# Fused attention and two feed-forward layers on one core: the turn of the row factors, the order of the output steps, the places of the weight splits and the queues of the last stores are changed

## Chip, cores and metric

The kernel runs on one core of one Trainium2 chip. The metric is the device time in microseconds (us) of one execution; the figure given for a kernel is the median over its runs.

## What is computed

```python
def _attn_ref(q, k, v, M_prev, z_prev, beta):          # B, H, S, D = 4, 8, 576, 64
    scores = scale * q @ k.T                           # causal, softmax over the row
    local = a @ v
    q_p = phi(q)                                       # phi(x) = max(x, 0) + exp(min(x, 0))
    mem_out = (q_p @ M_prev) / (q_p . z_prev + 1e-06)
    g = sigmoid(beta)                                  # one per head
    return g * mem_out + (1 - g) * local
x = attn_out as [2304, 512]
h = x @ w_in;   g = where(h >= 1, h, where(h <= -1, 0, (h + 1)**2 / 4));  x = g @ w_out
h = x @ w_in2;  g = maximum(0.01 * h, h);                                 out = g @ w_out2
```

The weights are 512 x 2048 and 2048 x 512 in float32.

## The kernel before

**Slots.** The 32 heads are worked in 16 pairs. Each pair makes two slots, one for its first 320 queries (`part` 0) and one for its last 256 (`part` 1), so there are 32 slots. A slot n has scores on TensorE (PE), row maxima with the mask on VectorE (DVE, `row_max`, L929 to L935), exponentials on ScalarE (ACT, `exps`), the memory product, and row sums and memory norms, which DVE turns into factors (`factors`, L969 to L983). One slot later the probabilities are transposed and multiplied by the values; two slots later the sum is scaled by the factors (`scale_memory` and `finish`), which gives x, and x is cut into a high part (ACT) and a low part (DVE) by `split_slot`. Every product of the feed-forward layers is three matmuls: high by high, high by low, low by high.

**Factors.** After `factors` has 16 numbers for each of 128 rows in `rnr`, four DVE instructions turn its 32x32 blocks into `rt` (32 rows of 128). SyncE (SP) sends the memory norms (`send_norms`, L373) and the first six rows of `rt` (`send_sums`, L379) to DRAM, and in the next slot reads them back, spread over the rows of each head (`spread_factors`, L389), into `bc`. Each `factors` waits until the transfers of the slot before have landed.

**Order of the work.** All orders are written out by hand. The first six slots (`OPENING`) run alone, each engine through its own `opening(n)`. From then on the program goes in ticks g, eight to a slot (k = g % 8), and each engine does its piece of the slot and its piece of the feed-forward work in each tick. The first layer begins with `hidden(0)` in the sixth opening slot, when the x of four slots is cut (`x_lo` at 4). A unit U is two blocks of 128 hidden columns for one group of tokens: `hidden` is two ticks of 12 matmuls, then ACT and DVE apply the function, ACT makes the high part `Gh`, GpSimd (POOL) the low part `Gl`, and `output` is two ticks of 6 matmuls (12 matmuls of 512 columns in all). `output` waits for `g_lo`, the semaphore of `Gl`, at its start. There are nine groups of 256 tokens in layer one and four groups of 512 and one of 256 in layer two.

**Weight splits.** The first layer's weights are also cut in two. ACT makes the high part and POOL (`w_in`, `wa_lo`) or DVE (`w_out`, `wb_lo`) the low part. Two dictionaries of ticks, `FIRST_AT` and `SECOND_AT`, say in which tick a block of 128 is cut; the first blocks are cut in the opening (`split_first(u)` and `split_second(u)` take two blocks at a time).

**End.** After the last `output`, ACT and DVE copy one PSUM bank each into `y2` (`group_out`), and SP stores the result with four DMAs (`store_group`, L480).

## Time and profile before

| | |
|---|---|
| median of 3 runs | 1018.81 us (1018.47 to 1020.52) |
| profiled execution, its time | 1017.8 us |
| its span in the trace | 1016.0 us |
| TensorE busy | 997.4 us of the span, 6174 matmuls |
| other engines busy | DVE 462.7, ACT 521.9, POOL 425.9 us |
| bytes moved by DMA | 66.36 MB |

The span runs from the first to the last instruction of the trace; the execution's own time is 1.8 us longer. "Busy" on TensorE counts each matmul from its start to its modelled end, and consecutive matmuls overlap, so a busy TensorE can still lose some tenths of a microsecond between two starts.

### The profile page before, as it was taken

To read this page: it belongs to the slowest core of one execution; us is meant where nothing else is said; L and a number is where in the kernel's file an instruction comes from. 1 tells how busy PE (TensorE), PEld (TensorE's weight loads), DVE (VectorE), ACT (ScalarE), POOL (GpSimd) and SP (SyncE) were. 2 spreads that over 40 slices of the span, in tenths; PEclk is the share of its full clock that TensorE was granted. 3 is DMA by queue.
4 is the path that set the end of the run, shared out by engine and by line. 5 is a ranking of instruction groups with operands and counts; after the bars stand their busy time and mean duration, and the time that the engine had idled before them with its cause. 6 is when DMAs were issued, how large, how long until landed. Compare 5 with 4: busy or idle time off the path is not lost.

```text
span 1016.0 us, 16703 instructions
## 1 busy us (share of the span) xinstructions
PE 997.4 (98%) x6174; PEld 865.7 (85%) x6174; DVE 462.7 (46%) x1269; ACT 521.9 (51%) x1113; POOL 425.9 (42%) x380
## 2 busy tenths in 40 slices
PE   7899999999999999999999999999999999999997
PEld 5688898889998989999999998888888888888896
DVE  6878776757666666667531256112122121211111
ACT  6687777777777767677534365222222222222221
POOL 2478655656455454645432278222222222222221
PEclk9999999999999999999999999999999999999999
DMA  7854232323322323323102254000100200100010
GB/s 181 213 168 113 56 81 69 69 75 77 78 66 67 85 74 75 67 66 91 34 14 58 68 202 145 21 1 20 43 21 1 63 21 1 54 10 1 1 43 21
DMA packets 96274, 66.36 MB, mean 65 GB/s; under 512 B 72064, under 2 KB 85824, under 8 KB 96192
## 3 DMA queue, kind: packets, MB, share of 16 engines
q1 hardware_dynamic: 95040, 61.09, 22.9%
q10 hardware_dynamic: 1152, 4.19, 1.3%
q8 instruction: 49, 0.80, 0.3%
q14 instruction: 33, 0.27, 0.1%
HBM read 54.53 MB, written 10.66 MB: 64 GB/s over the span
## 4 chain that ended last, share of the span: by engine, by line
PE 89%; DVE 4%; ACT 3%; issue 3%; DMA 1%; SPq 0%; POOLq 0%; POOL 0%; DVEq 0%; ACTq 0%
PE Hp L647 13%; PE Hp L648 13%; PE Hp L649 13%; PE Yp L670 7%; PE Yp L672 6%; PE Yp L671 6%; PE At L671 6%; PE At L670 6%; PE At L672 6%; PE At L569 4%; PE At L594 4%; PE At L518 3%; PE At L555 1%; ACT prob L699 1%; DMA gates<-beta 1%
## 5 line engine op out<-in xcount | busy, mean ns | idle before, releaser
L1248 POOL TENSOR_TENSOR Gl<-Gl_raw,Gh 128x512 fp32r<-128x512 f32 x144 | 190.9, 1326 | 420.7 <-ACT Gh L881 420.7
L647 PE MATMUL Hp<-Xh,WAh 128*128 128x256 f32 (+1 forms) x704 | 217.3, 309 | 1.6 <-DVE Xl L1091 1.6
L648 PE MATMUL Hp<-Xl,WAh 128*128 128x256 f32 (+1 forms) x704 | 212.6, 302 | 0.0
L649 PE MATMUL Hp<-Xh,WAl 128*128 128x256 f32 (+1 forms) x704 | 212.5, 302 | 0.0
L1107 DVE TENSOR_TENSOR Gl_raw<-Hp,Gl_raw 128x512 f32<-128x512 f32 x72 | 49.8, 692 | 297.5 <-ACT Gl_raw L873 297.5
L873 ACT ACTIVATE Gl_raw<-Hp 128x512 f32<-128x512 f32 x72 | 43.1, 598 | 230.4 <-PE Hp L649 230.4
L647 PEld LDWEIGHTS Hp<-Xh,WAh 128*128 128x128 f32 x704 | 133.8, 190 | 12.7 <-issue 2.0
L881 ACT ACTIVATE Gh<-Gl_raw 128x512 fp32r<-128x512 f32 x144 | 91.0, 632 | 98.9 <-DVE Gl_raw L1107 52.3
L648 PEld LDWEIGHTS Hp<-Xl,WAh 128*128 128x128 f32 x704 | 134.0, 190 | 6.7
L649 PEld LDWEIGHTS Hp<-Xh,WAl 128*128 128x128 f32 x704 | 133.9, 190 | 5.0
L670 PE MATMUL Yp<-WBh,Gh 128*128 128x512 f32 x320 | 132.9, 415 | 1.4 <-POOL Gl L1248 1.4
L672 PE MATMUL Yp<-WBh,Gl 128*128 128x512 f32 x320 | 125.2, 391 | 0.0
L671 PE MATMUL Yp<-WBl,Gh 128*128 128x512 f32 x320 | 125.2, 391 | 0.0
L699 ACT ACTIVATE prob<-prob,negmax 128x320 f32<-128x320 f32 (+2 forms) x160 | 88.0, 552 | 30.2 <-DVE negmax L934 30.1
L670 PE MATMUL At<-WBh,Gh 128*128 128x512 f32 x256 | 99.6, 389 | 0.0
L671 PE MATMUL At<-WBl,Gh 128*128 128x512 f32 x256 | 99.6, 389 | 0.0
L672 PE MATMUL At<-WBh,Gl 128*128 128x512 f32 x256 | 99.6, 389 | 0.0
L1109 DVE SCALAR_TENSOR_TENSOR Gl_raw<-Gl_raw,Hp 128x512 f32<-128x512 f32 x72 | 49.4, 686 | 92.2 <-ACT Gl_raw L877 92.1
L1163 POOL TENSOR_TENSOR Rl<-raw,Rh 128x704 fp32r<-128x704 f32 (+1 forms) x24 | 36.7, 1531 | 105.4 <-ACT Rh L740 105.4
L875 ACT ACTIVATE Gl_raw<-Hp,half 128x512 f32<-128x512 f32 x72 | 49.3, 685 | 60.0 <-PE Hp L649 59.1
L670 PEld LDWEIGHTS Yp<-WBh,Gh 128*128 128x128 f32 x320 | 60.3, 188 | 13.8 <-POOL Gl L1248 2.3
L672 PEld LDWEIGHTS Yp<-WBh,Gl 128*128 128x128 f32 x320 | 60.1, 188 | 13.5
(144 smaller groups left out, 1937.2 us busy)
## 6 DMA issues: line engine op xcount, KB each, us to landing
raw<-long SPq DMA_DIRECT2D x16, 480.0 KB, 4.0
WAl_raw<-w_in SPq DMA_DIRECT2D x12, 512.0 KB, 4.6
WBl_raw<-w_out SPq DMA_DIRECT2D x12, 512.0 KB, 3.9
Vs_raw<-v_long SPq DMA_DIRECT2D x16, 320.0 KB, 3.4
yT_scratch<-xraw SPq DMA_DIRECT2D x36, 128.0 KB, 2.5
prob<-yT_scratch SPq DMA_DIRECT2D x9, 512.0 KB, 4.2
out<-prob SPq DMA_DIRECT2D x36, 128.0 KB, 2.2
raw<-short SPq DMA_DIRECT2D x11, 384.0 KB, 3.8
```

Source lines behind the costliest of these rows:

```text
L647: pe.matmul(h, WAh[:, f, j, :], xh, start=(j == 0), stop=False)
L648: pe.matmul(h, WAh[:, f, j, :], xl, start=False, stop=False)
L649: last = pe.matmul(h, WAl[:, f, j, :], xh, start=False, stop=(j == DT - 1))
L670: pe.matmul(y, gh[:, w], WBh[:, f, :], start=(f == 0), stop=False)
L671: pe.matmul(y, gh[:, w], WBl[:, f, :], start=False, stop=False)
L672: last = pe.matmul(y, gl[:, w], WBh[:, f, :], start=False, stop=(f == FT - 1))
L699: sc.activation(p, p, ACT.Exp, scale=-1.0, bias=negmax[:, h, i:i + 1], accum_out=rn[:, col[h]:col[h] + 1]).then_inc(p_exp, 1)
L875: sc.activation(a, h, ACT.Relu, scale=0.5, bias=half[:, :]).then_inc(relu_done, 1)
L881: sc.activation(Gh[:, U % 2, :], act[:, U % 2, :], ACT.Copy).then_inc(g_hi, 1)
L1107: ve.tensor_tensor(a, h, a, ALU.max).then_inc(g_done, 1)
L1109: ve.scalar_tensor_tensor(a, a, 1.0, h, ALU.min, ALU.max).then_inc(g_done, 1)
L1248: gp.tensor_tensor(Gl[:, U % 2, :], act[:, U % 2, :], Gh[:, U % 2, :].bitcast(F32), ALU.subtract).then_inc(g_lo, 1)
```

## The change

1. `factors` turns all 128 rows of `rnr` with one DVE instruction into `rt` of 128 x 32 (each 32x32 block in its own place), where four instructions put them side by side. `send_sums` now writes all of `rt` to DRAM in 128 rows of 32 numbers, and the DMA's destination pattern sorts the blocks. The wait for `rt_out` counts one per slot.
2. `row_max` clears its turn cell once per head, not once per tile.
3. `output` takes the two high matmuls of three of its four (half, block) places in the first tick, and those of the fourth and all four low ones in the second. It waits for `g_hi` in the first tick and for `g_lo` in the second.
4. Opening: blocks 0 and 1 of `w_out` get their low part on POOL, not on DVE. Blocks 2 and 3 of `w_in` are cut one slot earlier, blocks 4 and 5 of `w_in` and 2 and 3 of `w_out` in the opening too (high parts). In the sixth opening slot POOL, not DVE, scales the memory part of slot 3, and DVE takes `split_slot` and `finish` in another order.
5. The tick tables: `w_in` blocks stand in ticks with k = 3 to 6, the high parts of `w_out` with k = 5 to 7, their low parts (a table of its own, `SECOND_LOW_AT`) mostly with k = 1 and 2 and one with k = 7.
6. Of the last four stores ACT issues two (`store_last`).

```diff
-FIRST_AT = {52: 4, 53: 5, 54: 6, 56: 7, 57: 8, 58: 9, 60: 10, 61: 11, 62: 12, 64: 13, 65: 14, 66: 15}
+FIRST_AT = {51: 6, 52: 7, 59: 8, 60: 9, 61: 10, 62: 11, 67: 12, 68: 13, 69: 14, 70: 15}
+SECOND_AT = {53: (4,), 54: (5,), 55: (6, 7), 61: (8,), 62: (9,), 63: (10, 11), 69: (12,), 70: (13,), 71: (14, 15)}
+SECOND_LOW_AT = {48: (2, 3), 55: (4,), 57: (5, 6), 58: (7,), 63: (8,), 65: (9, 10), 66: (11,), 71: (12,), 73: (13, 14), 74: (15,)}
...
-        rn, rnr, rt = sb("rn", [P, RN]), sb("rnr", [P, BLOCK]), sb("rt", [BLOCK, P])
+        rn, rnr, rt = sb("rn", [P, RN]), sb("rnr", [P, BLOCK]), sb("rt", [P, BLOCK])
...
+        def store_last(eng, t):
+
+            for e in range(2):
+                r, row = 2 * BLOCK * e + BLOCK * t, 2 * C + BLOCK * e
+                eng.dma_start(out.rearrange("(b q) d -> q b d", b=B)[row:row + BLOCK, 2 * t:2 * t + 2, :],
+                              y2[r:r + BLOCK, 0:2, :]).then_inc(out_stored, 16)
...
             def send_sums(n):
-                sp.wait_ge(rt_out, 4 * n + 4)
+                sp.wait_ge(rt_out, n + 1)
                 after(sp, sums_sent, 16 * n)
-                sp.dma_start(rn_dram[n, 0].rearrange("h (t p) -> (h t) p", p=P), rt[0:6, :]).then_inc(sums_sent, 16)
+                sp.dma_start(rn_dram[n, 0].rearrange("(c i r) -> i c r", i=P // BLOCK, r=BLOCK), rt[:, :]).then_inc(sums_sent, 16)
...
+            def output(U, tick):
+
                 i = group(U)
                 u = U - FIRST_UNIT[i]
+                high = [(t, a) for t in range(2) for a in range(2)]
+                pe.wait_ge(g_lo if tick else g_hi, U + 1)
+                for t, a in high[3:] if tick else high[:3]:
...
+                    pe.matmul(y, gh, WBh[:, f, :], start=first, stop=False)
+                    pe.matmul(y, gh, WBl[:, f, :], start=False, stop=False)
+                for t, a in high if tick else []:
...
+                    last = pe.matmul(y, gl, WBh[:, f, :], start=False, stop=(f == FT - 1))
...
-                    ve.memset(turn[:, 3 * h + i:3 * h + i + 1], 0.0)
+                    if i == 0:
+                        ve.memset(turn[:, h:h + 1], 0.0)
...
-                for i in range(P // BLOCK):
-                    p = slice(BLOCK * i, BLOCK * i + BLOCK)
-                    ve.transpose(rt[:, p], rnr[p, :]).then_inc(rt_out, 1)
+                ve.transpose(rt[:, :], rnr[:, :]).then_inc(rt_out, 1)
...
+                if n >= 3:
+                    split_slot(n - 3)
                 if n == OPENING - 1:
                     finish(last)
-                if n >= 3:
-                    split_slot(n - 3)
+                    split_slot(last)
                 least_q(front + 1)
...
-                if n == 1:
-                    split_second(0)
...
+                if n == 2:
+                    split_second(0)
...
+                if n == 3:
+                    split_first(1)
                 if n == OPENING - 1:
 
-                    gp.wait_ge(s_done, n + 1)
-                    split_first(1)
+                    gp.wait_ge(x_lo, last + 1)
+                    split_first(2)
```

**Order on POOL in the opening.** Before, from the first weight split to the first `Gl`, where `bc`, `xt` and `PTl_raw` are the factor, x and odd-slot places (L1182 `scale_memory`, L1188 and L1190 `finish`, L1238 `split_first`):

```order
L1238 TENSOR_TENSOR WAl<-WAl_raw,WAh 128x1024
L1182 TENSOR_TENSOR bc<-mem,bc 64x320 x2
L1188 TENSOR_TENSOR xt<-xt,bc 128x320
L1190 TENSOR_TENSOR xt<-xt,bc 128x320
L1182 TENSOR_TENSOR PTl_raw<-mem,PTl_raw 64x320 x2
L1188 TENSOR_TENSOR PTl_raw<-PTl_raw 128x320
L1190 TENSOR_TENSOR PTl_raw<-PTl_raw 128x320
L1182 TENSOR_TENSOR bc<-PTl_raw,bc 64x320 x2
L1188 TENSOR_TENSOR xt<-xt,bc 128x320
L1190 TENSOR_TENSOR xt<-xt,bc 128x320
L1238 TENSOR_TENSOR WAl<-WAl_raw,WAh 128x1024
L1182 TENSOR_TENSOR bc<-mem,bc 64x320 x2
```

and now (L1253 `split_first`, L1247 `split_second`, L1185 `scale_memory`, L1191 and L1193 `finish`), from the second block on:

```order
L1247 TENSOR_TENSOR WBl<-WBl_raw,WBh 128x1024
L1185 TENSOR_TENSOR bc<-mem,bc 64x320 x2
L1191 TENSOR_TENSOR xt<-xt,bc 128x320
L1193 TENSOR_TENSOR xt<-xt,bc 128x320
L1185 TENSOR_TENSOR PTl_raw<-mem,PTl_raw 64x320 x2
L1191 TENSOR_TENSOR PTl_raw<-PTl_raw 128x320
L1193 TENSOR_TENSOR PTl_raw<-PTl_raw 128x320
L1253 TENSOR_TENSOR WAl<-WAl_raw,WAh 128x1024
L1185 TENSOR_TENSOR bc<-PTl_raw,bc 64x320 x2
L1191 TENSOR_TENSOR xt<-xt,bc 128x320
L1193 TENSOR_TENSOR xt<-xt,bc 128x320
L1185 TENSOR_TENSOR PTl_raw<-mem,PTl_raw 64x320 x2
```

A split of `w_out` stands ahead of the first scaling, the second split of `w_in` between the second and third scaling, and the scaling of slot 3 is POOL's.

**Order on DVE between the factors of slot 1 and the maxima of slot 2.** Before (L974 to L983 `factors`, L1081 `split_second`, L933 and L934 `row_max`):

```order
L974 TENSOR_TENSOR rnr<-rn,rn_tiny 128x16
L976 RECIPROCAL rnr<-rnr 128x16
L978 TENSOR_TENSOR rnr<-rnr,rn_gate 128x16
L983 STREAM_TRANSPOSE rt<-rnr 32x32 x4
L1081 TENSOR_TENSOR WBl<-WBl_raw,WBh 128x1024
L933 MEMSET turn 1x1
L934 ISA prob,negmax<-Hp,mask 128x320
L934 ISA negmax 128x1
L933 MEMSET turn 1x1
```

and now:

```order
L990 TENSOR_TENSOR rnr<-rn,rn_tiny 128x16
L992 RECIPROCAL rnr<-rnr 128x16
L994 TENSOR_TENSOR rnr<-rnr,rn_gate 128x16
L997 STREAM_TRANSPOSE rt<-rnr 128x32
L950 MEMSET turn 1x1
L951 ISA prob,negmax<-Hp,mask 128x320
L951 ISA negmax 128x1
L951 ISA prob,negmax<-Hp,mask 128x192
```

Three turns, the split and the cells between the tiles are gone from this place.

**Order on PE in an output step** (L670 and L671 high part `Gh` by both parts of the weights, L672 low part `Gl`), before:

```order
L670 MATMUL Yp<-WBh,Gh 128x512
L671 MATMUL Yp<-WBl,Gh 128x512
L672 MATMUL Yp<-WBh,Gl 128x512
L670 MATMUL Yp<-WBh,Gh 128x512
L671 MATMUL Yp<-WBl,Gh 128x512
L672 MATMUL Yp<-WBh,Gl 128x512
```

and now the second tick of a step:

```order
L678 MATMUL Yp<-WBh,Gh 128x512
L679 MATMUL Yp<-WBl,Gh 128x512
L684 MATMUL Yp<-WBh,Gl 128x512 x4
```

The number of matmuls is the same; the low part is first read after eight matmuls, where it was read third.

## Rows read from the trace of the kernel before

**Rows 1.** The page: busy time of each engine over the span.
```profile
PE 997.4 (98%) x6174; PEld 865.7 (85%) x6174; DVE 462.7 (46%) x1269; ACT 521.9 (51%) x1113; POOL 425.9 (42%) x380
```

**Rows 2.** Busy time by stretch; columns as its first line says.
```profile
core 0: us, PE busy (x) PEld busy (x) DVE busy (x) ACT busy (x) POOL busy (x), PEclk, DMA share, GB/s
...
10.00:50.00 40.00, 31.84 (x212) 24.52 (x212) 33.82 (x162) 27.91 (x88) 15.42 (x14) 1.00 0.80 196
50.00:100.00 50.00, 47.35 (x313) 39.97 (x313) 37.82 (x100) 39.26 (x95) 38.66 (x33) 1.00 0.48 143
...
150.00:200.00 50.00, 50.00 (x371) 44.91 (x370) 34.28 (x123) 36.35 (x96) 29.24 (x30) 1.00 0.29 70
...
800.00:900.00 100.00, 100.00 (x443) 82.80 (x442) 17.62 (x23) 25.28 (x41) 23.50 (x19) 1.00 0.10 28
```

**Rows 3.** Timeline of DVE, fifth opening slot: start us, us, engine, line, operation.
```profile
34.69 0.49 DVE L934 CUSTOM_DVE_ANT_0 prob<-Hp,mask 128x320 f32<-128x320 f32 x1
...
36.40 0.82 DVE L940 COPY PTh_raw<-At 128x640 f32<-128x640 f32 x1
...
37.47 0.32 DVE L992 TENSOR_SCALAR phi<-Rh_raw 128x320 f32<-128x320 f32 x1
...
39.64 0.19 DVE L974 TENSOR_TENSOR rnr<-rn,rn_tiny 128x16 f32<-128x16 f32 x1 [0.16 <-ACT prob L699]
...
40.81 0.89 DVE L983 STREAM_TRANSPOSE rt<-rnr 32x32 f32<-32x32 f32 x4
...
41.74 0.49 DVE L934 CUSTOM_DVE_ANT_0 prob<-Hp,mask 128x320 f32<-128x320 f32 x1
```

**Rows 4.** Timeline of ACT in the same slot.
```profile
37.82 0.47 ACT L745 ACTIVATE phi<-phi 128x320 f32<-128x320 f32 x1 [1.12 <-DVE phi L992]
...
39.18 0.34 ACT L699 ACTIVATE prob<-prob,negmax 128x64 f32<-128x64 f32 x1
```

**Rows 5.** Timeline of DVE: the weight split after the second opening slot.
```profile
19.42 1.23 DVE L1081 TENSOR_TENSOR WBl<-WBl_raw,WBh 128x1024 fp32r<-128x1024 f32 x1
```

**Rows 6.** All groups by line: the clearing of the turn cell.
```profile
L933 DVE MEMSET turn<- 1x1 f32 x160 | 9.4, 59 | 22.8 <-PE At L518 22.0 <-PE Yp L518 0.6
```

**Rows 7.** DMA issues of the first 60 us: KB each, median us from issue to landing.
```profile
bc<-rn_scratch SPq DMA_DIRECT2D x6, 160.0 KB, 5.8
...
rn_scratch<-rnr SPq DMA_DIRECT2D x6, 2.5 KB, 4.6
```

**Rows 8.** Timeline of SP: the spreading of slot 3's factors.
```profile
38.51 1.26 SPq L389 DMA_DIRECT2D PTl_raw<-rn_scratch  x2
```

**Rows 9.** Timeline of DVE, sixth opening slot: the finish of slot 3.
```profile
44.19 0.99 DVE L1056 TENSOR_TENSOR PTl_raw<-mem,PTl_raw 64x320 f32<-64x320 f32 x2
```

**Rows 10.** Timeline of PE: the first matmul of the first layer.
```profile
47.19 0.38 PE L647 MATMUL Hp<-Xh,WAh 128*128 128x256 f32 x1 [1.57 <-DVE Xl L1091]
```

**Rows 11.** Timeline of PE: three waits after the opening.
```profile
57.62 0.50 PE L670 MATMUL Yp<-WBh,Gh 128*128 128x512 f32 x1 [0.51 <-POOL Gl L1248]
...
60.88 1.30 PE L582 MATMUL At<-PTh_raw,xraw 128*128 128x320 f32 x6 [0.57 <-DVE PTh_raw L940]
...
97.21 1.30 PE L582 MATMUL At<-PTh_raw,xraw 128*128 128x320 f32 x6 [0.87 <-DVE PTh_raw L940]
```

**Rows 12.** Timeline of POOL: a scaling.
```profile
29.86 1.82 POOL L1182 TENSOR_TENSOR PTl_raw<-mem,PTl_raw 64x320 f32<-64x320 f32 x2 [2.75 <-issue]
```

**Rows 13.** Timeline of DVE beside it.
```profile
29.94 0.98 DVE L992 TENSOR_SCALAR phi<-raw 128x320 f32<-128x320 f32 x1
```

**Rows 14.** Timeline of POOL: a split of two blocks.
```profile
41.63 2.36 POOL L1238 TENSOR_TENSOR WAl<-WAl_raw,WAh 128x1024 fp32r<-128x1024 f32 x1
```

**Rows 15.** Timeline of all engines at the end.
```profile
1007.07 1.27 POOL L1248 TENSOR_TENSOR Gl<-Gl_raw,Gh 128x512 fp32r<-128x512 f32 x1 [4.33 <-ACT Gh L881]
...
1008.39 0.50 PE L670 MATMUL Yp<-WBh,Gh 128*128 128x512 f32 x1 [0.68 <-POOL Gl L1248]
...
1012.19 1.73 SPq L480 DMA_DIRECT2D out<-prob  x4
```

More of the change, by code:

```diff
@@ L1148, in _ @@
                     unit(U + 1)
-                if g in SECOND_AT:
-                    split_weights(0, SECOND_AT[g])
+                for f in SECOND_LOW_AT.get(g, ()):
+                    split_weights(0, f)
                 for a in range(2):
```

106 lines of the change are left out of this document (50 added, 56 removed).

## Prediction

> **What bounds the kernel now.** I read the page first: TensorE is busy in 997.4 of 1016.0 us, no other engine in more than 522 [rows 1]. The busy time by stretch says where the other 19 us lie. TensorE is busy all the time from 150 to 200 us and from 800 to 900, and in every stretch of the view between and up to 1000; from 10 to 50 us it is busy in 31.84 of 40 us, from 50 to 100 in 47.35 of 50 [rows 2]. The granted clock is 1.00 in each of these rows. The change takes no matmul away (its output steps have the same twelve), so it can gain in three places alone: the opening, the waits between 50 and 100 us or soon after, and the end. From 150 us on TensorE runs without a wait, and what is gained ahead of that point arrives whole at the end.
>
> In the **opening** a slot takes 7.05 us (first maximum at 34.69, the next slot's at 41.74), and the timeline of DVE with that of ACT shows a single chain in it [rows 3, 4]: maxima from 34.69, copy of the weights at 36.40, a split of x, minimum of q at 37.47, then ACT's exponential of phi at 37.82 (it had waited 1.12 us for DVE), ACT's second head of exponentials until 39.18 + 0.34 = 39.52, then the factors at 39.64, which waited 0.16 us for ACT, and the four turns from 40.81. So whatever DVE drops there shortens each slot. A second chain runs beside it: factors to DRAM, spread back (slot 3's at 38.51) [rows 8], scaled and finished, cut, and only then may the first layer begin, at 47.19, after 1.57 us of waiting for the low part of x [rows 10].
>
> **The change part by part.**
>
> *Turns.* Four take 0.89 us, from 40.81 to the next clearing of the turn cell at 41.66 [rows 3]. One over 128 partitions has as many columns as each of the four, so I take 0.89 / 4 = 0.22 us; bounds 0.22 and 0.89 us, the latter if the cost goes by partitions. I choose the lower, as each of the four already works 32 lanes side by side. Gain 0.65 us in each of the five opening slots ahead of the first layer: 3.25 us.
>
> *Split of `w_out` off DVE.* 19.42 to the maxima at 20.57 [rows 5]: 1.15 us, all on the chain.
>
> *Turn cells.* Four of six go per slot. One is 59 ns [rows 6], partly beside its neighbour: 0 to 0.24 us a slot, I take 0.1, so 0.5 us for five.
>
> Together DVE's chain is 4.9 us shorter where the first layer begins.
>
> *The second chain.* It cannot take all of that. (a) The two scalings of the memory part of slot 3 take 0.99 us on DVE at 44.19 [rows 9] and 1.82 us on POOL [rows 12]: 0.8 us longer, ahead of the final addition. (b) The turned factors go out as 128 runs of 128 bytes, where six runs of 512 bytes went. Nearest is the transfer of the norms, 128 small runs, which lands 4.6 us after its issue in the opening [rows 7]; slot 3's spreading starts at 38.51, when the old one had landed, some 4 us after its issue. I take 0.4 us for it; bounds 0 and 1.2 (the 5.8 us of the spreading itself, rows 7, less 4.6). (c) The DMA engines are busy for 0.80 of 10 to 50 us [rows 2], which is 32 us of work; in 35 us it is 0.91, so landings get relatively later. The slack of this chain (DVE had the factors in hand at 44.19 without a wait) absorbs part of (a) and (b). I take 4.9 - 1.3 = **3.6 us** for the start of the first layer, between 1.8 (DMA cannot be pressed further) and 4.9. TensorE's own wait in front of that first matmul then grows from 1.57 to about 2.5 us, for the low part of x.
>
> On how small runs fare, the Trainium skill (DMA: Bandwidth & Descriptors, Specifications) states that a transfer needs 512 bytes for line rate and that below this the engine reads, modifies and writes. By it the sorting transfer, with a quarter of that per run, is the poorer form, and term (b) would stand at its upper bound: a gain of 2.8 us in place of 3.6.
>
> *Blocks 4 and 5 of `w_in`, 2 and 3 of `w_out` into the opening.* On ACT each pair is about as long as DVE's 1.23 us [rows 5] or less and lies after the last exponential of a slot, where ACT next waits for DVE's maxima. I cost it at nothing; its cover is the time between 39.52 and the next maximum at 41.74, 2.2 us, which shrinks to about 1.5; without it the exponentials of the first head start later, with ACT's 1.12 us of waiting behind them as a second cover. On POOL a pair takes 2.36 us [rows 14], one before slot 2's scaling (its factors land later than that) and one behind slot 3's.
>
> *After the opening.* TensorE has 2.65 us without work between 50 and 100 us [rows 2]. Three of its waits show what they are [rows 11]. At 57.62 it waited 0.51 us for `Gl`; the high part, which the new order needs, was there before. At 60.88 (0.57) and 97.21 (0.87) it waited for DVE's copy of the weights, behind which the trace shows splits of `w_out` queued. The new table puts them at k = 1 and 2, behind the maxima and the wait for the next keys, though now three ahead of the copy where one or two stood. POOL's splits of `w_in` move behind k = 3, and a DVE operation costs more while POOL works: the minimum of q took 0.98 us from 29.94 beside POOL's scaling from 29.86 [rows 12, 13], and 0.32 us alone [rows 3]. Three splits without POOL beside them cost less than two with it, so the copy comes earlier. I count these waits and the smaller ones like them as gone up to a remainder: **2.6 us**, between 0 and 4 (a matmul's modelled end hides the first tenths of each wait, so idle time understates it).
>
> *Output order elsewhere.* No wait between 150 us and 1000 us, so nothing: the same matmuls in another order.
>
> *End.* At 1008.39 the last step waited 0.68 us of idle time for the last `Gl` (1007.07 to 1008.34) [rows 15]. From 800 to 900 us, all of 512 columns, 443 matmuls are 0.226 us each [rows 2]; the eight high ones ahead of the first low one are 1.8 us, more than POOL's 1.27, so this goes: 0.9 us from start to start. The four last stores are issued in 1.73 us [rows 15]; two on each queue take 0.87, so the last is issued 0.85 us earlier; bounds 0.3 (the DMA engines share them) and 0.9. Together **1.75 us**.
>
> **Sum:** 3.6 + 2.6 + 1.75 = 7.95 us. The profiled execution took 1017.8 us with a span of 1016.0; the median of the runs is 1018.81, 1.0 above it, and I carry the difference over: 1018.81 - 7.95 = **1010.9 us**.
>
> **Rivals.**
>
> *DMA holds the opening.* If 0.80 of 40 us cannot be pressed, the first layer starts 1.8 us earlier, not 3.6. 1012.7 us. For it: factors land 4.6 to 5.8 us after issue [rows 7]. Against: only part of that is load on the engines.
>
> *The other engines take the early start back.* Between 50 and 100 us DVE is busy for 37.8, ACT for 39.3, POOL for 38.7 of 50 us [rows 2]. If one of them, not TensorE, sets the pace there, about 4 us of the 6.2 are lost: 1014.9 us.
>
> *POOL blocks DVE in the opening.* A split on POOL is 2.36 us [rows 14]. If a DVE operation that reads two SBUF operands comes just behind its start, it waits like that at 29.94 [rows 13], and the opening's chain loses up to 2 x 2.3 = 4.6 us at two new places: 1015.5 us. Against: the maxima and the copy behind them, 2.8 us, read PSUM. The Trainium skill (SBUF — State Buffer, SBUF: two separate sides) calls the shared port pair an exclusive lock, where the loser waits for the whole instruction; the 0.98 us agree with that, and by it this rival is real wherever the two meet.
>
> *The wide turn costs as much as the four.* The opening keeps 3.25 us, of which the second chain hid 1.3: 2 us lost, 1012.9 us.
>
> *Slower.* Each `factors` waits for the landing of the transfers of the slot before. If the sorted one takes the 5.8 us of the spreading [rows 7] plus another 1.2 behind it, a slot lasts these 7.0 plus the 1.4 us from the sums to the issue, 8.4 in place of 7.05: over five slots 6.8 us later, and with the 2.6 + 1.75 us of the other places, 1018.81 + 6.8 - 4.35 = 1021.2 us. It decides from 7.05 - 1.4 = 5.7 us of landing on. Against: the norms' 128 runs land in 4.6.
>
> **How the numbers follow.** Forecast 0.50, DMA-bound 0.14, taken back 0.14, wide turn 0.06, POOL's lock 0.08, slower 0.04, within 0.2% 0.04. The measurement of this kernel can tell about 0.2%, 2.0 us. All but the last two are faster: 0.92, with 0.04 for no change and 0.04 for slower. The range goes from 1006.8 us (4.9 + 4.0 + 1.8 = 10.7 us, and 1.3 for waits that idle time hides) to 1015.6, above the lock and the taken-back start.
>
> **What would show it.** One turn of 0.2 us per slot; opening slots of about 6.2 us; the first matmul of the first layer near 43.6; no wait of TensorE for `Gl` at the end, and under 1 us without work between 50 and 100 us; a span near 1008. It would be wrong if the first layer started after 46 us, or if TensorE showed new waits for DVE, ACT or POOL between 50 and 120 us.

## The result and the profile after

| | before | changed |
|---|---|---|
| median | 1019.72 us (6 runs, 1018.47 to 1020.52) | 1015.14 us (6 runs, 1014.48 to 1016.77) |
| profiled execution, its span | 1017.8, 1016.0 us | 1015.91, 1014.1 us |

The ratio is 0.9958, 95% interval [0.9946, 0.9971]: faster by 4.6 us (3.0 to 5.5 by the interval) where 7.95 were forecast. The page of the changed kernel:

```profile
PE 998.5 (98%) x6174; PEld 867.7 (86%) x6174; DVE 443.0 (44%) x1074; ACT 522.6 (52%) x1111; POOL 429.7 (42%) x382
```

DVE is relieved of 19.7 us [rows 1], but the rows below show that the opening did not become shorter by it. Busy time by stretch of the changed kernel, columns as in [rows 2]:

```profile
10.00:50.00 40.00, 31.66 (x195) 23.91 (x194) 27.19 (x116) 28.53 (x89) 19.82 (x18) 0.91 0.74 185
50.00:100.00 50.00, 49.85 (x341) 43.06 (x340) 38.93 (x90) 40.01 (x95) 36.27 (x31) 1.00 0.59 157
```

From 50 to 100 us TensorE now has 0.15 us without work, where it had 2.65 [rows 2]. From 10 to 50 us it does fewer matmuls (195 for 212), and the granted clock is 0.91, not 1.00. **The opening became longer in this profile.** DVE's timeline there (the maxima of the slots stand between the rows):

```profile
24.32 0.17 DVE L990 TENSOR_TENSOR rnr<-rn,rn_tiny 128x16 f32<-128x16 f32 x1 [1.38 <-DMA rn<-PTl_raw]
...
25.28 0.21 DVE L997 STREAM_TRANSPOSE rt<-rnr 128x32 f32<-128x32 f32 x1
...
31.91 0.49 DVE L963 COPY xt<-At 128x320 f32<-128x320 f32 x1 [2.38 <-DMA left_scratch<-xt]
33.66 1.76 DVE L990 TENSOR_TENSOR rnr<-rn,rn_tiny 128x16 f32<-128x16 f32 x1 [1.26 <-DMA rn<-mem]
...
43.44 0.49 DVE L951 CUSTOM_DVE_ANT_0 prob<-Hp,mask 128x320 f32<-128x320 f32 x1 [0.83 <-issue]
```

The turn is one instruction of 0.21 us, as forecast. But the slots, from first maxima to first maxima, are 6.2 us (6.48 to 12.69), 5.4, 7.3, 10.7 (25.43 to 36.11) and 7.3: the gain of the first two is given back. Three things stand in the long one. It waits 2.38 us for the store of a tail (the last columns of x, which SP sends to DRAM) and 1.26 us for the memory norms on their way into `rn` (`cut_norms`, 1.2 KB, issued ahead of `factors`); both are transfers. Then an instruction that takes 0.17 us at 24.32 takes 1.76 us at 33.66, until POOL's split ends at 35.39. That is in POOL's timeline:

```profile
33.03 2.36 POOL L1253 TENSOR_TENSOR WAl<-WAl_raw,WAh 128x1024 fp32r<-128x1024 f32 x1
```

And TensorE, idle in the meantime, comes back at half clock. PE's timeline, and busy time with granted clock (PEclk is the third number from the right) in stretches of 2 us:

```profile
38.66 2.39 PE L589 MATMUL At<-PTh_raw,xraw 128*128 128x320 f32 x6 [3.11 <-DVE PTh_raw L957]
49.57 0.39 PE L654 MATMUL Hp<-Xh,WAh 128*128 128x256 f32 x1 [1.24 <-DVE Xl L1094]
```

```profile
36.00:38.00 2.00, 0.00 (x0) 0.00 (x0) 2.00 (x16) 1.30 (x6) 1.19 (x2) 0.76 0.21 35
38.00:40.00 2.00, 1.34 (x3) 0.95 (x4) 1.84 (x3) 0.25 (x3) 1.84 (x3) 0.50 0.15 23
40.00:42.00 2.00, 2.00 (x9) 1.69 (x9) 1.34 (x4) 2.00 (x8) 0.59 (x1) 0.50 0.38 111
42.00:44.00 2.00, 2.00 (x14) 1.43 (x12) 1.10 (x7) 0.60 (x1) 0.00 (x0) 0.53 0.82 209
44.00:46.00 2.00, 1.91 (x17) 1.33 (x13) 1.20 (x11) 1.58 (x3) 1.61 (x2) 1.00 0.69 165
```

The six matmuls at 38.66 take 2.39 us, at full clock 1.30 [rows 11]. The first layer starts at 49.57, 2.4 us later than before [rows 10]; the forecast had it 3.6 us earlier. The **end**, all engines:

```profile
1006.08 1.29 POOL L1263 TENSOR_TENSOR Gl<-Gl_raw,Gh 128x512 fp32r<-128x512 f32 x1 [4.33 <-ACT Gh L895]
...
1008.38 1.07 PE L684 MATMUL Yp<-WBh,Gl 128*128 128x512 f32 x4
...
1010.20 0.79 SPq L343 DMA_DIRECT2D out<-prob  x2
1010.21 0.86 ACTq L343 DMA_DIRECT2D out<-prob  x2
```

`Gl` ends at 1007.37, a microsecond ahead of the first matmul that reads it, so the wait of [rows 15] is gone. The stores: from the first issue to the end of the span it was 1016.0 - 1012.19 = 3.8 us [rows 15], and is 1014.1 - 1010.20 = 3.9 us.

From profile to profile: opening +2.4 us; from the first layer's start to the start of the last four matmuls -4.4 us, which are 3.4 us of waits in the middle and 1.0 us of the last step; stores +0.1 us. That makes -1.9 us. The medians differ by 4.6 us, since the profile of before was taken of an execution 1.9 us under its median and that of after 0.8 us above its own. One execution's opening is thus no measure of the median's.

### The profile page after: what moved, and what is told of

The parts are those of the page before. It is cut to its first block, busy times and chain, and to the rows that moved or that the text cites. A ratio compares the mean times of both kernels' runs of the same rounds, so it can differ in the third digit from the quotient of the medians.

```text
span 1014.1 us, 16535 instructions
## 1 busy us (share of the span) xinstructions
PE 998.5 (98%) x6174; PEld 867.7 (86%) x6174; DVE 443.0 (44%) x1074; ACT 522.6 (52%) x1111; POOL 429.7 (42%) x382
## 2 busy tenths in 40 slices
DMA packets 100112, 66.77 MB, mean 66 GB/s; under 512 B 76096, under 2 KB 89664, under 8 KB 100032
## 4 chain that ended last, share of the span: by engine, by line
PE 90%; DMA 3%; DVE 3%; SPq 2%; ACT 1%; issue 1%; DVEq 0%; ACTq 0%
PE Hp L654 13%; PE Hp L655 13%; PE Hp L656 13%; PE Yp L678 7%; PE Yp L679 7%; PE Yp L684 7%; PE At L679 6%; PE At L678 6%; PE At L684 6%; PE At L576 4%; PE At L601 4%; PE At L525 3%; DMA raw<-short 2%; PE At L562 1%; DMA rn<-mem 1%
## 5 line engine op out<-in xcount | busy, mean ns | idle before, releaser
L887 ACT ACTIVATE Gl_raw<-Hp 128x512 f32<-128x512 f32 x72 | 43.1, 598 | 230.4 <-PE Hp L656 230.4
L684 PE MATMUL Yp<-WBh,Gl 128*128 128x512 f32 x320 | 85.7, 389 | 0.0
L679 PEld LDWEIGHTS Yp<-WBl,Gh 128*128 128x128 f32 x320 | 60.4, 189 | 9.5
```

The costliest lines, as they stand in the source:

```text
L679: pe.matmul(y, gh, WBl[:, f, :], start=False, stop=False)
L684: last = pe.matmul(y, gl, WBh[:, f, :], start=False, stop=(f == FT - 1))
```

## Experiments

The ratio is to the runs of the kernel before that were timed beside each version. "First layer" is the start of its first matmul in the profiled execution (before: 47.19, changed: 49.57).

| run | median, us (runs) | ratio to before, interval | first layer |
|---|---|---|---|
| e1 order alone | 1018.60 (12) | 0.9988 [0.9979, 0.9998] | 48.35 |
| e2 turn alone | 1018.54 (12) | 0.9986 [0.9976, 0.9996] | 47.70 |
| e11 places and stores, no order, old turns | 1017.46 (12) | 0.9981 [0.9971, 0.9991] | 46.93 |
| e3 changed, split behind factors | 1015.11 (6) | 0.9956 [0.9942, 0.9970] | 47.19 |
| e4 changed, loads late | 1014.94 (6) | 0.9955 [0.9941, 0.9968] | 45.79 |
| e5 both of these | 1016.34 (5) | 0.9963 [0.9951, 0.9975] | 45.75 |
| e6 both, TensorE filled | 1017.07 (12) | 0.9967 [0.9954, 0.9980] | 46.86 |
| e7 changed, TensorE filled | 1015.39 (5) | 0.9954 [0.9942, 0.9965] | 47.70 |
| e13 changed, one store queue | 1014.84 (6) | 0.9953 [0.9936, 0.9970] | 48.08 |
| e15 changed, filled, split behind | 1015.21 (9) | 0.9959 [0.9946, 0.9972] | 48.42 |
| e8 changed, old turns | 1014.11 (5) | 0.9946 [0.9934, 0.9958] | 48.23 |
| e12 old turns, filled, split behind | 1013.98 (5) | 0.9941 [0.9929, 0.9953] | 46.54 |
| e14 old turns, split behind | 1013.99 (6) | 0.9938 [0.9923, 0.9954] | 46.77 |
| e16 one turn, four transfers | 1016.39 (6) | 0.9969 [0.9957, 0.9981] | 47.36 |
| e9 changed, small weight loads | 1014.57 (6) | 0.9950 [0.9937, 0.9963] | 47.72 |
| e10 before, small weight loads | 1022.74 (6) | 1.0028 [1.0016, 1.0040] | 51.80 |

### The parts alone

**e1, the output order alone**: `output(U, tick)` of the change in the kernel before.

```diff
-                if a == 0:
-                    pe.wait_ge(g_lo, U + 1)
+                high = [(t, a) for t in range(2) for a in range(2)]
+                pe.wait_ge(g_lo if tick else g_hi, U + 1)
+                for t, a in high[3:] if tick else high[:3]:
```

> The kernel before with the new output order alone. Theory (the low-part waits are the order's own gain): TensorE's waits for Gl at 57.6, 93.7 and in the last step vanish, the opening is as before with the first matmul of the first layer near 47.2 us; about 0.9 us from the last step and 0.7 to 1.2 us from the two earlier ones, so 1.6 to 2.1 us faster than before (0.16 to 0.2%). Rival (another wait takes their place, the copy by DVE at 61 and 97 us): only the 0.9 us of the last step.

It gave 1.2 us by the ratio (0.2 to 2.1). In its profile the last step's wait is gone, but from the first layer to 150 us TensorE is still without work for 2.83 us. PE's timeline names what it waits for there:

```profile
60.15 1.27 PE L582 MATMUL At<-PTh_raw,xraw 128*128 128x320 f32 x6 [0.49 <-ACT PTh_raw L725]
62.04 1.30 PE L582 MATMUL At<-PTh_raw,xraw 128*128 128x320 f32 x6 [0.62 <-DVE PTh_raw L945]
...
95.62 0.50 PE L671 MATMUL Yp<-WBh,Gh 128*128 128x512 f32 x1 [0.45 <-DVE WBl L1091]
```

None is for `Gl`: the order removes only those. ACT's and DVE's copies of the weights and DVE's split of `w_out` are still in the way.

**e2, the turn, its sorting transfer and the turn cells alone.**

```diff
-                for i in range(P // BLOCK):
-                    p = slice(BLOCK * i, BLOCK * i + BLOCK)
-                    ve.transpose(rt[:, p], rnr[p, :]).then_inc(rt_out, 1)
+                ve.transpose(rt[:, :], rnr[:, :]).then_inc(rt_out, 1)
```

> The kernel before with the one turn, the sorting transfer and the fewer turn cells, all weight splits where they were. Theory (DMA holds the opening: landings of the factors, of the tail and of the norms cannot come sooner, and DVE then waits for them): the first matmul of the first layer comes at most 1.5 us before 47.2 us, with DVE waiting for DMAs in the third to fifth opening slots, and the total is 0 to 2 us faster than before. Rival (the opening was lengthened by the moved splits alone): each opening slot is 0.7 us shorter, the first matmul near 44 us, total 3 to 4 us faster. Second rival (the sorting transfer itself is slow): the first matmul later than 47.2 us.

1.4 us by the ratio, where DVE drops 0.65 + 0.1 us in each of five slots. In its profile the first layer starts 0.5 us later than before, the sign that the second rival named; the runs are faster all the same, so where the 1.4 us come from is not shown.

**e11, the places** (weight splits, scaling on POOL, stores on two queues), without order and turn.

```diff
-            def output(U, tick):
+            def output(U, a):
...
-                ve.transpose(rt[:, :], rnr[:, :]).then_inc(rt_out, 1)
+                for i in range(P // BLOCK):
+                    p = slice(BLOCK * i, BLOCK * i + BLOCK)
+                    ve.transpose(rt[:, p], rnr[p, :]).then_inc(rt_out, 1)
```

> The changed kernel with the four turns and with the output order of before: what is left is where the weight splits stand, POOL's scaling of slot 3, the fewer turn cells and the two queues of the last stores. Theory (the places of the splits are what removes TensorE's waits from 50 to 150 us): idle TensorE time from the first layer's start to 150 us 1.5 us or less where before has 2.8, the last step's wait for Gl is back, total 2 to 4 us faster than before (1 us slower than with the new order). Rival (the output order removes them): idle time 2.5 us or more, total at most 1.5 us faster than before.

1.9 us by the ratio (0.9 to 3.0); 1.86 us without work are left between the first layer and 150 us, where before had 2.79 and the changed kernel has 0.31. Its largest wait is now for `Gl`, as PE's timeline shows:

```profile
60.01 0.51 PE L676 MATMUL Yp<-WBh,Gh 128*128 128x512 f32 x1 [1.77 <-POOL Gl L1260]
```

So order and places clear each other's remainder. By ratios, alone they give 1.2 and 1.9 us, together (e8) 5.5 us, and the interval of e8 lies clear of both.

### The opening: POOL's lock, the loads, the clock

**e3: POOL's split of blocks 2 and 3 of `w_in` waits for the factors of its slot.**

```diff
                 if n == 3:
+                    gp.wait_ge(rn_gated, n + 1)
                     split_first(1)
```

> The changed kernel, with one wait more: POOL's second split of w_in waits for the gated factors of slot 3. Theory (POOL's split blocked DVE's first factor instruction, 1.76 us where others take 0.17): that instruction takes under 0.5 us, the fifth opening slot starts 1.5 us sooner, TensorE is idle 1.5 us less there and its granted clock falls for a shorter time or not at all; 1.5 to 3 us faster than the changed kernel (about 1012 to 1013.5 us). Rival (the slot waits for the landing of transfers anyway): the same time within 0.5 us.

The 1.76 us are gone. DVE's and POOL's timelines:

```profile
32.50 0.18 DVE L990 TENSOR_TENSOR rnr<-rn,rn_tiny 128x16 f32<-128x16 f32 x1 [0.30 <-ACT prob L711]
...
33.58 2.37 POOL L1254 TENSOR_TENSOR WAl<-WAl_raw,WAh 128x1024 fp32r<-128x1024 f32 x1 [1.11 <-ACT WAh L842]
```

The lock is shown, and in this profile the first layer starts 2.4 us earlier than in the changed kernel. But a fall of the clock from 48.0 to 51.4 us stands in the first layer, and the median is the changed kernel's. Whether the earlier start is the edit's or this execution's, one profile doesn't tell. The forecast of 1.5 to 3 us failed, and its rival, the same time within 0.5 us, holds.

**e4: ACT issues its load of blocks 4 and 5 of `w_out` later.**

```diff
-                    load_second(2)
...
+                    load_second(2)
```

> The changed kernel with the load of blocks 4 and 5 of w_out (512 KB) issued two opening slots later. Theory (the DMA engines are what the shortened opening waits for): norms and tail of the fourth opening slot land 1 us or more sooner, DVE's 2.38 and 1.26 us of waiting in that slot shrink together by 1.5 us or more, and the first matmul of the first layer comes 1.5 us or more before the changed kernel's 49.6 us; total 1.5 to 3 us faster than the changed kernel. Rival (landings are slow for another reason, the order on one queue or the latency of small runs): waits unchanged, the same time within 0.5 us.

The slot that took 10.7 us takes 7.0 (25.52 to 32.52) and the first layer starts at 45.79, yet the median is 1014.94 us. Busy time by stretch shows what the early start meets, a first layer at half clock:

```profile
44.00:46.00 2.00, 0.21 (x1) 0.21 (x2) 1.19 (x4) 0.42 (x1) 0.26 (x2) 0.53 0.15 41
46.00:48.00 2.00, 2.00 (x10) 2.00 (x11) 1.86 (x2) 1.41 (x2) 2.00 (x1) 0.50 0.59 134
48.00:50.00 2.00, 2.00 (x11) 2.00 (x10) 1.42 (x5) 0.12 (x1) 0.34 (x1) 0.50 0.83 239
50.00:52.00 2.00, 2.00 (x14) 1.72 (x15) 0.00 (x0) 0.75 (x2) 1.09 (x2) 0.77 0.99 386
```

**e5: the edits of e3 and e4 together.**

```diff
                 if n == 3:
+                    gp.wait_ge(rn_gated, n + 1)
...
-                    load_second(2)
...
+                    load_second(2)
```

> The changed kernel with POOL's second split of w_in behind slot 3's factors and the load of blocks 4 and 5 of w_out two slots later. Theory (two causes, each with its own place): the fourth opening slot takes under 7 us, the first matmul of the first layer comes near 45 us (4.5 us before the changed kernel's), and the total is 1 us or more under that of either alone, near 1013.5 us, as long as the granted clock holds; where it falls to 0.5 within the first layer, each us at 0.5 costs half a us. Rival (one limit stands behind the other): same as the later load alone, 1015 us.

**e6: the same, with extra matmuls whose results nobody reads, four in a slot and ten ahead of the first layer.**

```diff
                 for h in range(2):
+                    if h == 1 and b <= 4:
+                        keep_warm(4)
...
+                if U == 0 and a == 0:
+                    keep_warm(10)
```

> As the last one, and TensorE is given 4 idle-filling matmuls in each of opening slots 2 to 6 where it waits for DVE's copy, and 10 where it waits for the low part of x, so that its granted clock should not fall. Theory (the fall of the granted clock after idle stretches eats what the opening gains): the clock stays at 1.00 until the end, and the total is 1 to 2 us under that without the fillers, near 1012 us. Rival (the fillers delay the scores, and the clock cost little): no faster than without them.

Neither bore out its theory: 1016.34 and 1017.07 us, above e3 and e4. In e5 the first layer starts at 45.75, but 3.23 us without work follow up to 150 us; in e6 1.79 us do. Nearly all of it is one wait. Timelines of POOL, ACT and PE in e5:

```profile
55.15 1.88 POOL L1185 TENSOR_TENSOR bc<-mem,bc 64x320 f32<-64x320 f32 x2 [6.80 <-issue]
```

```profile
58.94 0.42 ACT L865 ACTIVATE Xh<-xt 128x256 fp32r<-128x256 f32 x1 [2.95 <-POOL xt L1193]
```

```profile
60.09 3.13 PE L589 MATMUL At<-PTh_raw,xraw 128*128 128x320 f32 x12 [3.04 <-ACT PTh_raw L732]
```

The factors of the next slot, whose second spreading is issued at 47.2 us, land 7.8 us later, at 55.0. POOL scales only then, ACT cuts that x before it copies the weights, and TensorE waits for the copy. At the same place e6 waits 1.58 us, e16 1.43 and e8 0.89; e4, whose factors land at 50.8, does not wait. So an early first layer can meet the same limit, the landing of factors, one slot later. That shows where these executions lost time. The twelve runs of e6 lie between 1012.23 and 1019.93, and why these two versions meet it more often, if they do, is not settled.

**e7: the changed kernel with the extra matmuls alone** (the lines of e6 in it).

```diff
+                    if h == 1 and b <= 4:
+                        keep_warm(4)
...
+                if U == 0 and a == 0:
+                    keep_warm(10)
```

> The changed kernel with these fillers alone. Theory: no row of the granted clock at 0.5 between 10 and 60 us, opening slots 3 and 4 as long as before (they wait for DMAs), total 1 to 2.5 us under the changed kernel's 1015.1. Rival (the clock matters little): the same within 0.5 us.

The clock stays at 1.00 up to 1009.7 us, and three of five runs have a mean clock of 1.00 where none of the changed kernel's six has. The time is unchanged at 1015.39 us. So the fall of the clock is real, and removing it with these matmuls buys nothing in the median. That is not the same as a fall that costs nothing: among the executions of one version, those with a mean clock of 1.00 are shorter, 1017.9 against 1019.1 us in e1 (six and six) and 1015.1 against 1016.2 in e15 (four and five). Falls come with idle time that costs by itself, and the extra matmuls take time too; no run parts the three.

**e9 and e10: six of the eight weight loads of the opening cut to 64 bytes a row**, in the changed kernel (e9) and in the one before (e10). Blocks 2 to 7 of both weights of the first layer are then almost all zeros, so most of what they give is left out. POOL clears their places first.

```diff
+                sc.wait_ge(filled, 2)
+                sc.dma_start(WAraw[:, 2 * u, 0, 0:16], wa1[u][:, 0:16]).then_inc(wa_in[0][u], 16)
...
+            gp.memset(WAraw[:, 2:8, :, :].rearrange("p a j m -> p (a j m)"), 0.0).then_inc(filled, 1)
+            gp.memset(WBraw[:, 2:8, :].rearrange("p a m -> p (a m)"), 0.0).then_inc(filled, 1)
```

> The changed kernel with six of the eight weight blocks of the opening not loaded: of each of the three later loads of w_in and of w_out that ACT issues only 64 bytes a partition are moved, the rest is zero (part of layer one is left out; the number of instructions is the same). Theory (the weight loads beside them are what makes the small transfers of the opening late): DVE's waits for norms and tail vanish, the opening slots take 6 to 6.5 us each, the first matmul of the first layer comes near 43 to 44 us, total 4 to 6 us faster than the changed kernel. Rival (the chain of small transfers is late by itself, by latency and by its place on SP's queue): slots of 7 us or more remain, first matmul after 46 us.

> The kernel before with the same six loads cut to 64 bytes a partition. Theory (before, DVE's and ACT's chain set the pace and the transfers were hidden just barely): slots of 7 us as before or 0.3 us shorter, first matmul of the first layer near 46 to 47 us, total 0 to 1.5 us faster than before. Rival (transfers bound the kernel before too): first matmul under 45 us, total 2 us or more faster.

The clearing had a price of its own, at the very start (POOL's timeline, and DVE's):

```profile
2.69 2.66 POOL L1283 MEMSET WAl_raw<- 128x3072 f32 x1
5.28 2.66 POOL L1284 MEMSET WBl_raw<- 128x3072 f32 x1
```

```profile
3.34 4.79 DVE L1015 TENSOR_SCALAR phi<-raw 128x320 f32<-128x320 f32 x1 [2.35 <-DMA raw<-short]
```

The first maxima come at 9.49 us in both, so I compare from there. In e9 the first layer starts 38.2 us after them, where the changed kernel takes 43.1; its slots are 6.2, 5.6, 7.1, 6.7 and 6.1 us, 6.3 on the mean, and the waits of 2.38 and 1.26 us are gone. In e10 it is 42.3 us, where before takes 47.19 - 5.84 = 41.35. The times agree. e10 is 2.9 us above before by the ratio, with first maxima that are 3.65 us late, so the smaller loads give it some 0.8 us. e9 is 0.8 us under the changed kernel by the ratios although its first maxima are 3.0 us late, so they give it some 3.8 us. **So the weight loads lengthen the new opening by some 4 us and the old one by less than 1.** DVE's chain was the old limit; once it is short, landings are the limit.

### The end

**e13: all four last stores on SP again, in the changed kernel.**

```diff
                     store_last(sp, 0)
+                    store_last(sp, 1)
...
-                    sc.wait_ge(y_out, 2 * i + 2)
-                    store_last(sc, 1)
```

> The changed kernel with all four last stores issued by SP, as before. Theory (the last landings are set by the shared DMA engines and not by the issue, as the changed kernel's 3.50 us from first issue to last landing against 3.37 of before suggest): the last landing stays 3.3 to 3.6 us behind the first issue and the median is 1014.7 to 1015.7 us, that of the changed kernel. Rival (the two queues save what the prediction gave them): the last landing comes 0.85 us later and the time is 1016.0 us.

The span is 1012.4 us and the first issue stands at 1008.56: 3.8 us, against 3.9 with two queues. DMA issues of the last microseconds, in e13 and in the changed kernel (KB each, median us from issue to landing):

```profile
out<-prob SPq DMA_DIRECT2D x4, 128.0 KB, 2.1
```

```profile
out<-prob SPq DMA_DIRECT2D x2, 128.0 KB, 2.5
out<-prob ACTq DMA_DIRECT2D x2, 128.0 KB, 2.9
```

What is issued earlier lands later after its issue. Two queues save nothing.

### The turn and its sorting transfer

**e8: the changed kernel with four turns and the six-run transfer.**

```diff
-                sp.dma_start(rn_dram[n, 0].rearrange("(c i r) -> i c r", i=P // BLOCK, r=BLOCK), rt[:, :])
+                sp.dma_start(rn_dram[n, 0].rearrange("h (t p) -> (h t) p", p=P), rt[0:6, :])
...
+                for i in range(P // BLOCK):
+                    p = slice(BLOCK * i, BLOCK * i + BLOCK)
+                    ve.transpose(rt[:, p], rnr[p, :]).then_inc(rt_out, 1)
```

> The changed kernel with the four turns and the transfer of six runs as before (the turn cells stay as changed). Theory (the landings of transfers set the pace of the third to fifth opening slots, so that DVE's time is covered): the first matmul of the first layer within 1 us of the changed kernel's 49.6 us, total within 1 us. Rival (the turn is worth its 0.65 us a slot): first matmul 3 us later, total 3 us more.

1014.11 us: without the turn the kernel is, if anything, faster.

**e12: old turns, e3's wait and the fillers (four in a slot, eight at the end)**, the version that these runs pointed to.

```diff
-                ve.transpose(rt[:, :], rnr[:, :]).then_inc(rt_out, 1)
+                for i in range(P // BLOCK):
...
+                        keep_warm(4)
...
+                    gp.wait_ge(rn_gated, n + 1)
```

> The changed kernel with the four turns and small transfer of before, POOL's second split of w_in behind slot 3's factors, and the idle fillers for TensorE. Theory (each takes one loss away and none adds one): clock at 1.00 through the opening and the first layer, total 1 to 2.5 us under the changed kernel (1013 to 1014). Rival (the run-to-run spread of the transfers' landings in the opening covers all of it): within 0.7 us of the changed kernel.

**e14: e12 without fillers. e15: e12 with the one turn.** (The excerpts are against e12: e14 takes its `keep_warm` lines out, e15 puts the lines of e2 in.)

```diff
-                        keep_warm(4)
...
-                    keep_warm(8)
```

> The combined version (four turns and the six-run transfer, the split of w_in blocks 2 and 3 behind the factors) without the extra matmuls that fill TensorE's idle time. Theory (a fall of the granted clock in or behind the opening costs about 1.7 us where it lasts 3.4 us on busy matmuls, and it comes in most runs without the filling): a dip of 3.4 or 6.8 us stands in the profile between 30 and 65 us, and the median is 1014.8 to 1015.8 us, 1 to 1.5 us above the combined one. Rival (the filling does nothing; the gain of the combined version is the lock's and the turns'): 1014.0 us, whether or not there is a dip.

```diff
-                for i in range(P // BLOCK):
...
+                ve.transpose(rt[:, :], rnr[:, :]).then_inc(rt_out, 1)
```

> The combined version with the one turn and the sorting transfer put back, so that neither the lock nor a fall of the clock hides what the turn gives. Theory (the turn's 0.65 us a slot is lost to waits for landings): the first layer starts at 46.0 to 47.0 us as in the combined version (46.54), the median is 1013.6 to 1014.6 us. Rival (the turn was hidden only by the lock and the clock): the first layer starts at 44.5 us or before and the median is 1012.0 us or less.

e12 and e14 have one median, 1014.0 us, though e14's profile has a fall of the clock at 47.1 us: the fillers are worth nothing in the median. e15 is at 1015.2, the changed kernel's time. The runs fall into two groups, and what parts them is the turn with its transfer alone. Four turns: e8, e12, e14, 1013.98 to 1014.11 us, sixteen runs with a mean of 1014.0. One turn: the changed kernel, e3, e4, e7, e13, e15, 1014.84 to 1015.39 us, 38 runs with a mean of 1015.4 (e5 and e6, also with one turn, lie above). Standard errors of the means are 0.2 us each. Pair by pair, with the turn as the only difference, it is 1015.14 against 1014.11 (changed, e8), 1015.21 against 1013.98 (e15, e12) and 1015.11 against 1013.99 (e3, e14). Single intervals of the ratio overlap, and in the old places (e2) the same edit gained 1.4 us: what it is worth hangs on what stands beside it.

How the shorter chain can end later is seen in e15, where no split of POOL lies on the factors and the clock is 1.00 up to the last microsecond. DVE's timeline, with one row of POOL's and one of PE's:

```profile
32.61 0.49 DVE L967 COPY xt<-At 128x320 f32<-128x320 f32 x1 [1.58 <-DMA left_scratch<-xt]
...
38.99 0.49 DVE L967 COPY PTl_raw<-At 128x320 f32<-128x320 f32 x1 [0.55 <-DMA left_scratch<-PTl_raw]
...
44.73 0.49 DVE L1072 TENSOR_TENSOR PTl_raw<-PTl_raw 128x320 f32<-128x320 f32 x1 [0.64 <-DMA PTl_raw<-rn_scratch]
46.97 0.49 DVE L1075 TENSOR_TENSOR PTl_raw<-PTl_raw 128x320 f32<-128x320 f32 x1 [1.75 <-POOL PTl_raw L1189]
47.95 0.42 DVE L1098 TENSOR_TENSOR Xl<-PTl_raw,Xh 128x256 fp32r<-128x256 f32 x1 [0.48 <-ACT Xh L869]
```

```profile
44.83 2.04 POOL L1189 TENSOR_TENSOR PTl_raw<-mem,PTl_raw 64x320 f32<-64x320 f32 x2 [2.85 <-issue]
```

```profile
48.42 0.39 PE L658 MATMUL Hp<-Xh,WAh 128*128 128x256 f32 x1 [1.80 <-DVE Xl L1098]
```

The same in e12, DVE and POOL:

```profile
44.28 0.48 DVE L1074 TENSOR_TENSOR PTl_raw<-PTl_raw 128x320 f32<-128x320 f32 x1
...
45.76 0.43 DVE L1100 TENSOR_TENSOR Xl<-PTl_raw,Xh 128x256 fp32r<-128x256 f32 x1 [0.48 <-ACT Xh L868]
```

```profile
42.27 1.80 POOL L1191 TENSOR_TENSOR PTl_raw<-mem,PTl_raw 64x320 f32<-64x320 f32 x2 [0.82 <-POOL xt L1199]
```

The slot's first chain is kept up by landings (1.58 and 0.55 us), so the sixth slot's maxima start at 41.26 in e15 and at 41.50 in e12: of five times 0.65 us, 0.24 is left. And slot 3's factors, whose second spreading is issued at 39.32, land at 44.71 in e15, 5.4 us later; in e12 at 38.65 and 42.15, 3.5 us. Only then may POOL scale, DVE add and cut: the first layer starts 1.9 us later, with the shorter chain. These are one profile of each: e3 and e4, also with one turn, start the first layer at 47.19 and 45.79, so it is not shown that the late landing is the turn's doing. e9 shows the same end (a wait of 1.76 us for POOL's scaling at 46.27).

**e16: e3 (one turn, split behind the factors) with four transfers of six runs, one for each block**, so 24 runs of 128 bytes in place of 128. The page counts DMA packets: 96,274 before, 100,112 in the changed kernel, 97,425 here.

```diff
-                sp.dma_start(rn_dram[n, 0].rearrange("h (t p) -> (h t) p", p=P), rt[0:6, :]).then_inc(sums_sent, 16)
+                for i in range(P // BLOCK):
+                    sp.dma_start(rn_dram[n, 0].rearrange("h (t p) -> (h t) p", p=P)[:, BLOCK * i:BLOCK * i + BLOCK],
+                                 rt[BLOCK * i:BLOCK * i + 6, :]).then_inc(sums_sent, 16)
```

> As the combined version without fillers, with the one turn, but its six rows of sums go out of each of the four blocks by a transfer of their own (four transfers, 24 runs of 128 bytes in all), where the sorting transfer sends 128 runs. Theory (the three versions with four turns in the new places are at ratios 0.9938 to 0.9946, those with one turn and 128 runs at 0.9953 to 0.9959, so the 128 runs cost more than the turn saves, some 1.1 us): ratio 0.993 to 0.9945, about 1013.5 to 1014.3 us beside a before of 1019.8. Rival (the one turn in its place brings the loss, or each further transfer of the opening costs as much as the many runs): ratio 0.9950 to 0.9965, 1015 us or more.

1016.39 us: the rival's side. Three more transfers a slot, whose issues add some 0.9 us to SP's queue, cost more than the 84 packets a slot that they save (100,112 less 97,425, over 32 slots). It can't tell whether the sorting transfer costs by its packets or by what else comes with one turn, since it has a cost of its own. One such thing is the issue itself: one sorting transfer holds SP for 0.58 us, the six-run one for 0.29 to 0.45, the four of e16 for 1.45, and the medians of e14, e3 and e16 (1013.99, 1015.11, 1016.39 us) stand in this order. No run isolates it. That stays open.

## Why the prediction was off

**The step that failed** is that of the second chain: "It cannot take all of that", 1.3 us off 4.9, and 3.6 us left for the first layer's start. Of these at most about 1 us is left: the other steps account for 2.6 + 0.9 = 3.5 us as forecast, and for 4.4 as profiled, of 4.6 measured. Taking the turn out makes the kernel 1.0 to 1.2 us faster by medians (e8 against the changed kernel, e12 against e15, e14 against e3), not 3.25 slower. What stands in the place of the forecast gain are waits for landings, 2.38 and 1.26 us in the changed kernel's fourth slot, and the prediction's own sign of being wrong, a first layer after 46 us, came at 49.57.

What the prediction left out is how short the transfers' lead already was. The two transfers that the changed kernel waits for land just ahead of their use before the change too. SP's and DVE's timelines before:

```profile
33.75 0.61 SPq L373 DMA_DIRECT2D rn_scratch<-rnr  x1
34.68 0.29 SPq L379 DMA_DIRECT2D rn_scratch<-rt  x1
35.06 0.38 SPq L397 DMA_DIRECT2D left_scratch<-PTl_raw  x1
...
36.08 0.59 SPq L366 DMA_DIRECT2D rn<-mem  x1
```

```profile
39.00 0.48 DVE L946 COPY PTl_raw<-At 128x320 f32<-128x320 f32 x1
```

The tail lands 3.6 us after its issue, at 38.7, for the copy at 39.00; the memory norms land 3.0 us after theirs, at 39.1, for the factors at 39.64 [rows 3]. That is 0.3 and 0.5 us of slack, less than the 0.65 us that one slot was to lose. And the one turn does not bring these transfers forward, as SP's timeline of the changed kernel shows:

```profile
35.95 0.61 SPq L383 DMA_DIRECT2D rn_scratch<-rnr  x1
36.66 0.58 SPq L389 DMA_DIRECT2D rn_scratch<-rt  x1
...
38.44 0.59 SPq L376 DMA_DIRECT2D rn<-mem  x1
```

SP issues them behind `send_norms` and `send_sums`, on one queue: the last one 2.33 us after the start of `send_norms` before, and 2.49 us now. DVE comes to its use of them earlier by what the turn saves, and so it waits. This is read from one slot of each profile; how long a transfer takes to land varies besides.

- *Turns*: one takes 0.21 us (forecast 0.22); the instruction was priced right, its worth was not. I took DVE's chain as the slot's limit from [rows 3], where the wait of 0.16 us at 39.64 is short. The next limit stood within half a microsecond of it, as shown above.
- *DMA*: I put the sorting transfer at 0.4 us, bounds 0 to 1.2. As a sum over the kernel that price is too small: with the turn's own gain it ends on the other side of zero, by 1.1 us. The rule of the Trainium skill on short runs (DMA: Bandwidth & Descriptors, Specifications), by which the prediction would have put the first layer's gain at 2.8 us in place of 3.6, leaned the right way, and not far enough; that it is the reason, e16 does not show.
- *Rival "DMA holds the opening"*: the right place, too small a price. It left 1.8 us of gain; e9 against e10 shows the landings as the new limit.
- *Rival "POOL blocks DVE"*: real at one place, 1.76 us for a 0.17-us instruction, and the trace agrees with the exclusive lock of the Trainium skill (SBUF — State Buffer, SBUF: two separate sides). I had looked for it behind the maxima and the copy, and it came at the factors, which the wait for the norms had moved into the split. Taken away (e3; e14 against e8) it changes no median. This rival's 1015.5 us and the 1014.9 of "the other engines take the early start back" lie nearest to the 1015.14 measured, and that is luck: neither mechanism is where the changed kernel's time went.
- *The clock* was not in the sum at all. I read 1.00 in each row of [rows 2] and held it for given. Falls to 0.5 come at different places in different versions (37.1 us in the changed kernel, 44.1 in e4, 48.0 in e3, 61.6 in e5), with waits of TensorE of 3.0 to 3.2 us beside them in these four. They go with part of the runs' spread and of this profile's late start, and e7 and e12 against e14 show no gain in the median from filling the waits.
- *"After the opening", 2.6 us*: right. 2.79 us without work became 0.31 (2.5 us; 3.4 from start to start). The prediction names both kinds of wait, for `Gl` and for the copies; what e1, e11 and e8 add is that clearing one kind leaves the other. In the changed kernel's profile no wait for DVE, ACT or POOL took their place. The rival in which the other engines take it back is not refuted by that: with the first layer at 45.75 us, e5 waits 3.04 us for ACT and through it for POOL's x.
- *End*: the last step 0.9 us, measured 1.0. The stores: 0.85 us forecast, nothing found (e13). I had given the shared DMA engines a lower bound of 0.3 us; no gain of the order of 0.85 us is left.
- *"The wide turn costs as much"* falls with 0.21 us. *"Slower"* had a mechanism that e15 and e5 show, factors that land late, but the kernel is not slower: the other gains are larger.

The best version is e12, 1013.98 us with five runs between 1013.00 and 1014.12; e14 reaches the same with fewer edits, and so, within the noise, does e8, which is the change without its turn and sorting transfer. They are 1.0 to 1.2 us under the changed kernel by medians.

**What stays open:** why the factors land as late as 7.8 us after their issue in e5 and 3.5 to 5.5 us in e4; what the 3.5 to 5 us from issue to landing are made of, which remain with the weight loads cut; and whether packets, the longer issue on SP or something else that comes with the one turn costs the microsecond. The time that SP waits for that transfer to land, 10 to 50 us, sums to 4.1 to 7.6 us in the profiles with the sorting transfer and whole weight loads, and to 2.3 to 5.8 with six runs; the ranges overlap and do not decide it.

## What to carry to other kernels

Before you count what an engine drops from a chain of slots, look how long ahead of its use each transfer of the slot lands: where that is no more than the time you save in the slot, the next limit is the transfer, and a cheaper instruction bought with a dearer transfer can end behind. Order and place of two kinds of waits are to be changed together, since each alone leaves the other's wait. And one profile's opening may be 2 us off the median's: let medians of several versions that share an edit decide, as the two groups here did.

## What the runs showed of the hardware

- A 128x16 TENSOR_TENSOR of 0.17 us on DVE took 1.76 us when it met a 2.36-us split on POOL, and ended with it (35.42 and 35.39 us). A TENSOR_SCALAR, 0.32 us elsewhere, took 4.79 us beside two POOL MEMSETs of 2.66 us each, which read nothing, and ended at 8.13 us, the second MEMSET at 7.94.
- The granted clock fell to 0.50 in the opening in a wait of TensorE of 3.11 us (in the changed kernel, from 37.1 to 43.9 us), and the matmuls that met it took 2.39 us in place of 1.30. It fell at other places in other versions.
- Four stores of 128 KB on one queue or on two ended 3.8 and 3.9 us after the first issue.
- In e9, with most of the weight loads of the opening cut, the norms sent to DRAM (2.5 KB) still took 3.5 to 4.8 us from issue to landing in the later slots, and each transfer that spreads the factors 3.5 to 4.4 us, where the changed kernel has 3.3 to 6.4: most of a landing is not the weights' load.
